# The first pass of a chunked linear-attention loop: when its row loads and the early expert weights are issued

**Profiler page.** The page is one execution under the profiler, slowest core; times in us unless marked ns, Lnnn a source line. Parts: engine busy times, 40 slices in busy tenths (PEclk is TensorE's granted clock), DMA queues, the critical chain, the costliest instruction groups (busy, mean ns, idle before and its releaser), DMA issues.

```text
span 282.0 us, 10393 instructions
## 1 busy us (share of the span) xinstructions
PE 261.2 (93%) x4505; PEld 221.5 (79%) x4505; DVE 153.3 (54%) x296; ACT 88.9 (32%) x175; POOL 30.5 (11%) x45
## 2 busy tenths in 40 slices
PE   8965899999999998999999979999999999999992
PEld 8954778787777886433458769999999999999992
DVE  5766488888888885347112378253533523525203
ACT  1222255455445453220212173222222222222200
POOL 3212022221222222200000000000000000000000
PEclk9999599999999999999998699999999999999998
DMA  5955689999999999979912900030030200300303
GB/s 160 377 209 205 206 282 329 395 366 378 390 388 381 338 363 395 415 274 383 422 58 85 362 2 1 0 113 0 0 112 0 83 28 0 112 0 0 114 0 117
DMA packets 16324, 55.30 MB, mean 196 GB/s; under 512 B 1936, under 2 KB 5200, under 8 KB 15408
## 3 DMA queue, kind: packets, MB, share of 16 engines
q1 hardware_dynamic: 13216, 43.90, 42.2%
q10 hardware_dynamic: 3088, 11.14, 10.4%
HBM read 50.32 MB, written 4.72 MB: 195 GB/s over the span
## 4 chain that ended last, share of the span: by engine, by line
PE 79%; DVE 14%; issue 4%; ACT 1%; POOL 0%; DVEq 0%; POOLq 0%
PE ps L1176 12%; PE ps L1175 12%; PE ps L1177 12%; PE ps L910 8%; DVE pt L659 6%; PE ps L944 6%; DVE pt L656 6%; PE ps L876 5%; PE ps L922 5%; PE ps L1160 4%; PE ps L1045 4%; PE ps L1068 4%; PE ps L1013 2%; PE ps L1077 1%; PE ps L1117 1%
## 5 line engine op out<-in xcount | busy, mean ns | idle before, releaser
L1176 PE MATMUL ps<-w2l,hh 128*128 128x384 f32 x192 | 64.5, 336 | 0.0
L1175 PE MATMUL ps<-w2h,hh 128*128 128x384 f32 x192 | 64.4, 335 | 0.0
L1177 PE MATMUL ps<-w2h,hl 128*128 128x384 f32 x192 | 64.2, 335 | 0.0
L811 DVE SCALAR_TENSOR_TENSOR hl<-ps,hh 128x512 fp32r<-128x512 f32 x48 | 32.9, 689 | 57.2 <-ACT hh L557 57.2
L557 ACT ACTIVATE hh<-ps 128x512 fp32r<-128x512 f32 x48 | 28.7, 600 | 74.1 <-PE ps L1160 74.1
L1176 PEld LDWEIGHTS ps<-w2l,hh 128*128 128x128 f32 x192 | 36.0, 188 | 1.6
L1175 PEld LDWEIGHTS ps<-w2h,hh 128*128 128x128 f32 x192 | 36.0, 188 | 0.7
L1177 PEld LDWEIGHTS ps<-w2h,hl 128*128 128x128 f32 x192 | 36.1, 188 | 0.0
L424 POOL TENSOR_TENSOR kt<-intk,kttab 128x384 f32<-128x384 f32 x24 | 24.1, 1005 | 78.0 <-DVE rkb L627 53.1
L627 DVE TENSOR_TENSOR rkb<-ind,tab 128x1024 f32<-128x1024 f32 x24 | 30.0, 1249 | 1.2 <-DMA ind<-dmaj 1.1
L910 PE MATMUL ps<-rkb 64*64 64x128 f32 x768 | 27.8, 280 | 0.0
(11 more groups left out here) (163 smaller groups left out, 312.4 us busy)
## 6 DMA issues: line engine op xcount, KB each, us to landing
ind<-dmaj SPq DMA_DIRECT2D x22, 512.0 KB, 7.5
wearly<-wa ACTq DMA_DIRECT2D x21, 512.0 KB, 7.0
intk<-tmaj SPq DMA_DIRECT2D x24, 384.0 KB, 6.6
wearly<-wa SPq DMA_DIRECT2D x4, 1536.0 KB, 10.5
out<-acc SPq DMA_DIRECT2D x5, 768.0 KB, 3.6
wlate<-wa SPq DMA_DIRECT2D x4, 768.0 KB, 8.5
wlate<-wa SPq DMA_DIRECT2D x2, 1536.0 KB, 8.4
wmid<-wa SPq DMA_DIRECT2D x1, 1536.0 KB, 7.7
```

Of the source, the lines that this page charges most:

```text
L811: v.scalar_tensor_tensor(out=hl[:, f % 4, :], in0=ps[:, f % 4, :], scalar=0.0, in1=hh[:, f % 4, :].bitcast(F32), op0=ALU.max, op1=ALU.subt ...
L1175: mm(o, a_h, w2h[:, f, :], start=(f == 0), stop=False)
L1176: mm(o, a_h, w2l[:, f, :], start=False, stop=False)
L1177: ins = mm(o, a_l, w2h[:, f, :], start=False, stop=(f == KF - 1))
```

**Timings so far.**

| | before |
|---|---|
| median of 3 runs | 283.29 us |
| profiled execution, its own time | 283.82 us |
| its span | 282.0 us |
| PE busy | 261.2 us (93%) |
| DVE busy | 153.3 us (54%) |
| ACT busy | 88.9 us (32%) |
| DMA, mean | 196 GB/s, 55.30 MB |
| `intk` and `ind` issued in steps 0, 1, 2, 3 | 15.92 and 16.29, 22.35 and 22.72, 29.60 and 29.97, 35.13 and 35.50 us |
| first weight thirds issued | 22.36, 29.61, 35.14, 39.24 us |
| last weight third issued | 103.66 us |
| first products of expert layer 1 | 121.80 us |

**Computes.**

```python
# attention: B, H, S, D = 4, 8, 768, 48
for t in range(S):
    cur = einsum('bhd,bhe->bhde', u * k[t], v[t])
    y[t] = einsum('bhd,bhde->bhe', r[t], state + cur)
    state = w * state + einsum('bhd,bhe->bhde', k[t], v[t])
x = y.reshape(3072, 384)
# soft mixture: 8 experts, 4 slots each, F = 1024
logits = x @ phi
d = softmax(logits, axis=0)
slots = (d.T @ x).reshape(8, 4, 384)
so[e] = relu(slots[e] @ w1[e]) @ w2[e]
x = softmax(logits, axis=1) @ so.reshape(32, 384)
# hard mixture: every token to its best expert
e = argmax(x @ w_gate); p = softmax(x @ w_gate)
out = p[e] * (relu(x @ w1b[e]) @ w2b[e])
```

**Patch.**

`load_t(3)` is no longer issued at the start. In the first pass the loads of the steps ahead wait for the scores of the step as well: after the scores of step n (n = 0 to 3) and the end of step n-1 comes `load_t(n + 3)`, then `load_d(n + 4)`. From step 4 on the order of issue is that of before. The weight thirds go at the end of steps 3 to 23 in place of 1 to 21, in the order of the pieces 0, 2, 4, 6, 1, 3, 5. Each piece has a semaphore of its own, and the layers wait for the pieces that they use.

```diff
--- before.py
+++ after.py
@@ -195,8 +195,7 @@
         t_done = sem("t_done")
         lg_done = sem("lg_done")
         tok_done = sem("tok_done")
-        wpre = sem("wpre")
-        w_in = {p: sem(f"w_in{p}") for p in range(7, 2 * E)}
+        w_in = [sem(f"w_in{p}") for p in range(2 * E)]
         lts_ready = sem("lts_ready")
         rm_ready = sem("rm_ready")
         ltok_done = sem("ltok_done")
@@ -278,6 +277,8 @@
         def one(t, i):
             return t[0:1, bass.ds(i, 1)]
 
+        EARLY = (0, 2, 4, 6, 1, 3, 5)
+        LOADS = [3 if p in EARLY else 2 if p in (7, 8) else 1 for p in range(2 * E)]
         PARTS = ((0, 3), (3, 6))
         NCONST = 9
         NCONST2 = NCONST + 1 + 7
@@ -320,12 +321,21 @@
             load_d(2)
             load_t(2)
             load_d(3)
-            load_t(3)
-            for n in range(4, STEPS):
-                sp.wait_ge(pre_ready, n - 3)
-                load_d(n)
+
+
+            for n in range(PAIRS):
+                sp.wait_ge(sc_done, n + 1)
+                if n:
+                    sp.wait_ge(y_done, n)
+                load_t(n + 3)
+                sp.wait_ge(pre_ready, n + 1)
+                load_d(n + 4)
+            for n in range(PAIRS + 3, STEPS):
                 sp.wait_ge(y_done, n - 3)
                 load_t(n)
+                if n + 1 < STEPS:
+                    sp.wait_ge(pre_ready, n - 2)
+                    load_d(n + 1)
 
             def load_piece(p):
                 sp.dma_start(piece[p], wa[p]).then_inc(w_in[p], 16)
@@ -445,9 +455,9 @@
                     sc.dma_start(ind[gap, 0, :, :], step_of(dmaj, 0)[:, 0:LO, 0:2]).then_inc(ind_in[0], 16)
 
             def load_third(i):
-                p, w = i // 3, PIECE // 3
+                p, w = EARLY[i // 3], PIECE // 3
                 cols = slice(i % 3 * w, (i % 3 + 1) * w)
-                sc.dma_start(piece[p][:, cols], wa[p, :, cols]).then_inc(wpre, 16)
+                sc.dma_start(piece[p][:, cols], wa[p, :, cols]).then_inc(w_in[p], 16)
 
             sc.wait_ge(wu_in, 48)
             load_gaps()
@@ -490,8 +500,8 @@
                 a.activation(xs[0:R2, :, :].rearrange("p b (m t) -> p m b t", m=2),
                              ps[0:R2, YB:YB + 2, 0:B * HALF].rearrange("p m (b t) -> p m b t", b=B),
                              ACT.Copy).then_inc(xs_ready, 1)
-                if 1 <= n <= 21:
-                    load_third(n - 1)
+                if n >= PAIRS - 1:
+                    load_third(n - PAIRS + 1)
 
             sc.wait_ge(lg_done, STEPS + 1)
             lts_copy(NC - 1)
@@ -1035,8 +1045,7 @@
 
             def layer1(q):
                 for e in (2 * q, 2 * q + 1):
-                    if 2 * e in w_in:
-                        pe.wait_ge(w_in[2 * e], 32 if e == 4 else 16)
+                    pe.wait_ge(w_in[2 * e], LOADS[2 * e] * 16)
                 if q >= 2:
                     pe.wait_ge(hs_ready, q - 1)
                 for k in range(KD):
@@ -1060,8 +1069,7 @@
                 pe.wait_ge(hz_ready, q + 1)
                 for i in range(2):
                     e = 2 * q + i
-                    if 2 * e + 1 in w_in:
-                        pe.wait_ge(w_in[2 * e + 1], 32 if e == 3 else 16)
+                    pe.wait_ge(w_in[2 * e + 1], LOADS[2 * e + 1] * 16)
                     _, w2 = weights(e)
                     for f in range(KF):
                         j = f % 4
@@ -1079,7 +1087,6 @@
                 ins.then_inc(ct_done, 1)
 
             pe.wait_ge(sit_ready, 1)
-            pe.wait_ge(wpre, 21 * 16)
             layer1(0)
             layer1(1)
             turn_h(0)
```

**After the run.** Faster: a run takes 1.2% less time than it did.

The changed kernel takes 280.61 us (median of 4, 279.01 to 280.93), the kernel before on the same chip 283.00 us: ratio 0.988, 95% interval 0.983 to 0.993. Timed again later on another occasion it took 280.79 us (6 executions, 278.55 to 281.21) against 284.35 us, ratio 0.985 (0.980 to 0.989). So it is faster, by 1.2 and 1.5% by the two ratios and by 0.8 and 1.3% by the medians. The profiled execution took 280.60 us, its span is 278.8 us. (A ratio leaves out executions in a slower state and is not the quotient of the two medians given, so the two can differ by some tenths of a per cent.)

The account below looks back on a forecast made before the run. The prediction took TensorE's first-pass chain, with waits for instructions and a slow clock, to set the end. Giving back 0.8, 2.0, 0.3 and 1.2 us made 4.3 us, for 279.0 us, from 276.5 to 282.6 us.

Parts of the forecast that it names:

- 1.83: First pass, TensorE's wait before the scores of step 1: 0.8 of its 1.83 us was to come back.
- the long wait: First pass, TensorE's wait in step 2: 2.0 of its 2.81 us was to come back.
- instruction fetches held up by traffic: First pass: TensorE waits 1.83 and 2.81 us for its own instructions, whose DMA fetches share the way with the rows.
- The sizes of the waits: First pass, TensorE's waits: 0.8 of 1.83 us, 2.0 of 2.81 us and 0.3 us of a shorter wait come back.
- a third wait: First pass, a shorter wait in step 1: 0.3 us was to come back.
- the prediction's way to the other side: First pass: held back rows and fetches meet elsewhere, stalls stay, later weights reach expert layers 2 us late: 285.5 us; slower 0.06.
- the long stall: First pass, TensorE's 2.81 us wait in step 2: 2.0 us of it was to come back.
- The clock: First pass, half clock at 28 to 32 us: with the long stall, 1.2 of 1.8 us was to go.
- a gain in the first pass reaches the end whole: First pass to the end: all 4.3 us gained lie on the chain that sets the end.
- Weights at the end: Behind step 21: two thirds, 1 MB, some 3 us, fit into some 6.8 us free at 122 to 148 us.
- The row loads kept their lead: First pass: row loads keep over a step of lead, so nothing was added for them.
- The late start of the weights: Steps 1 and 2: a weight third less traffic in each, so that instruction fetches find less in their way; no separate size.

**Why the prediction was mostly right, and which terms missed.**

The prediction said 279.0 us, 276.5 to 282.6, with 0.70 for faster by over 1%. Measured were 280.61 us and, later, 280.79 us, ratios 0.988 and 0.985: in the range and, by both ratios, faster by over 1% (the first interval reaches to 0.993). By the medians the gain is 2.4 and 3.6 us of the forecast 4.3 us.

**The main cause.** In the first pass of the loop TensorE waits for its own instructions, and these come through the same DMA engines as the rows and weights. The trace does not name the engine of a packet of instructions; but in all eight profiles each long wait of TensorE in the first pass that is left without a releaser ends 2.2 to 2.9 us behind such a packet. The chain had 5.11 us of such waits before (1.83, 0.47 and 2.81 us) and has 2.17 us after; in a second profile 1.70 us. In the long wait the packet of instructions went out at 26.25 us, amid 406 GB/s of rows and weights, and TensorE went on at 28.80 us; after the change it went out at 22.00 us, alone, with 0.07 us left of the wait (1.17 us in the second profile, in which the wait of the step before was missing). With the new order of the rows and the old start of the weights, the kernel took 280.62 us and 282.00 us in two sets (before: 283.92 and 284.35 us, ratio 0.989 both times). So holding back the rows makes most of the gain. With only the first pair of loads held back it took 282.29 us, ratio 0.997 (0.993 to 1.001).

**That the waits are instruction fetches held up by traffic: borne out, with a remainder.** With the row loads of steps 4 to 7 cut to 32 bytes a row, 1.62 us of waits stay with almost no other traffic. By that run some 3.5 of the 5.11 us were traffic's, and the change took 2.9 to 3.4 us of those: 0.1 to 0.6 us are left to win by moving loads. This is an estimate from single executions, and not a firm floor: the 0.75 us that this run waits in step 1 is missing in the second profile of the changed kernel, with rows moving. Nor did the cut loads make the kernel faster: 280.30 us.

**The sizes of the waits: missed one by one, nearly right in sum.** The prediction gave back 0.8 of 1.83, 2.0 of 2.81 and 0.3 us of a third wait, 3.1 us. Measured: all of the 1.83, since the first two loads that are held back are now issued at 13.70 and 14.07 us, behind the packet of instructions at 13.25; before they were issued at 8.13 and 10.32 us and the packet came at 15.25; 2.74 of the 2.81; minus 0.28 of the third; and minus 1.35 us for a wait in step 3 that it did not foresee. In sum 2.94 us. The step that failed is that it took each wait by itself. The packets follow one another: without row traffic each begins 1.3 to 1.6 us after TensorE went on with the one before. So a fetch that comes sooner moves the next one to another place in the traffic: after the change TensorE went on at 24.52 us, the next packet began 2.5 us later, at 27.00, with the rows issued at 22.40 and 22.78 us still moving, and the wait was 1.35 us. With no row traffic it is 0.53 us. Before the change this packet began at 30.00 us, 1.2 us after TensorE went on, and there was no wait: at half clock TensorE took 5.3 us from there to the logits of step 3 (28.80 to 34.10 us), after the change, at full clock, 3.1 us (24.52 to 27.62). So the waits and the clock, which the sum adds up apart, are not independent: full clock brings TensorE to the next block of instructions sooner. Held back rows and fetches that meet at another point were the prediction's way to the other side; they did meet, for 1.35 us, and the long stall did not stay.

**The clock: a step that failed.** 1.2 of some 1.8 us were to come back, because the long wait was gone. Before the change the clock was at half its rate from 27.25 to 34.25 us, and step 3 took 5.52 us in place of 3.69. In the first profile after it was at half from 31.00 to 34.50 us, all of it in products, and one step took 5.02 us in place of 3.69: 1.3 us lost, so only 0.5 us came back. A second profile of the same kernel shows full clock throughout the first pass, all 1.8 us back; and with the rows alone held back, the slow stretch is in one profile and not in the other. The waits and the clock then add up to the gain at the first expert product within 0.2 us: 2.94 and 0.5 us against 3.32 us by which it came sooner (121.80 and 118.48 us), and in the second profile 3.41 and 1.8 us against 5.20 us (116.60 us). The prediction linked the clock to a wait, and a wait seems to be in it, though one that it did not foresee: of the six profiles with rows held back, the clock fell in the two with 1.35 us of wait in step 3, 1.1 and 1.7 us after it, and not in the four with 0.53 us. By the Trainium skill, TensorE: Matmul & The Clock Gate, section What's actually happening, the gate has a half and a full rate and activity lifts it to the full one; the windows of the first pass agree, 0.50 or 1.00 but for those in which the clock changes. Why that wait is long in one execution and short in another, and whether it makes the clock fall, is not settled by these runs.

**That a gain in the first pass reaches the end whole: true in some executions only.** In the first profile of the changed kernel it did: 3.32 us at the first expert product, 3.2 us of the span. In the second, with no slow clock in the first pass, the first expert product came at 116.60 us in place of 118.48, 1.88 us sooner, but the span was 278.6 against 278.8 us: the clock fell to 0.50 at 146.75 us in place of 150.25, and 1.6 us were lost there. The profile of the run without row traffic shows the same, low from 147.00 us, with its first expert product at 116.81 us and a span of 278.8 us. With the rows alone held back, the clock fell at 158 us, after TensorE had waited 1.7 us for the weights of the hard mixture: first expert product at 117.76 us, span 279.3 us. With only the first pair of loads held back, nothing was lost: 118.17 and 278.5 us, without a slow clock in the first pass.

**Weights at the end: right.** 1 MB moved behind step 21 and no layer waited: 19.69 us from the first expert product to the last w2 group, before and after. The forecast looked for the room at 122 to 148 us; there the DMA share fell from 0.74 to 0.62, and at 113 to 122 us it rose from 0.88 to 1.02, so that the room of that stretch is used up. The row loads kept their lead, as forecast: no row load stands in the chain of the first pass after the change.

**The late start of the weights.** Alone it gave a ratio of 0.992 (0.987 to 0.996), by the medians 282.68 against 283.92 us, and in its profile the wait of step 2 was 1.46 us in place of 2.81; the clock fell twice there, so that not all of this need be the weights'. On top of the rows its worth is not settled: 280.79 against 282.00 us in one set (ratios 0.985 and 0.989), with overlapping intervals, while the rows alone had 280.62 us in the other. The order of the pieces and the semaphores were not tried by themselves; the chain shows no wait for the early weights before or after.

**What to carry to other kernels.**

Where the first pass of a long loop is slower than the later ones and the chain says "issue" with operands ready, look for the packets of the instruction queue, and place bulk loads behind them rather than in front; a run with the loads cut to a few bytes shows how much of the wait traffic owns, here some 3.5 of 5.1 us; take more than one profile of it. Count gains in a chain of fetches as a chain, with the speed at which the engine runs between two fetches, and do not count on a clock that falls in some executions only: follow the gain to the end of the span before believing it.

**What the runs showed that was not expected.**

- From the packet to TensorE going on it takes 2.2 to 2.9 us in all eight profiles, up to 2.7 us with 5 GB/s of other traffic, 2.6 us with 406: what traffic delays is the start of the packet. It is not alone in that: without row traffic the packet of step 1 began at 18.2 us, in the second profile of the changed kernel at 17.3 us.
- The clock's fall in the first pass comes and goes with the execution: present in one and absent in the other profile of each of two kernels, the changed one and the one with the rows alone. It goes with the wait of step 3, 1.35 us where it is present and 0.53 us where it is absent.
- The stretch at half clock behind the soft mixture lasts 7 us in most profiles and 10.5 us in two of the four executions that had no slow clock in the first pass; there it took back 1.6 us of what these had gained.
- With the clock full before the hard mixture, TensorE waited 1.7 us there for that mixture's weights: the next limit lies close behind.
